# Experts' token split on ScalarE, token mixing with full 128-row tiles, and a new order of steps for the last head pair

## The diff under test

Four things change.

- The high parts of the experts' tokens are copied by ScalarE for all batches (before for batch 0 alone), and the step comes after `turn_p` of the first tile instead of ahead of it.
- The 64 unused rows of the short tile (`wt1h`, `wt1l`, `xh`, `xl`, tile index 4) are set to zero once, on VectorE in unit 0, and `first` multiplies all 128 rows.
- In the last pair, `scales` of the first two tiles is done ahead of the fourth tile's scores step, and `turn_scales` one tile earlier.
- At the end, `proj_out` of tile 1 comes behind the last values instead of ahead of them.

```diff
         if n < UNITS:
             steps.append(("norm_pooled", n))
+        if n == 0:
+            steps.append(("pads",))
...
         for i in range(ST):
+            if n == end and i == 2:
+                steps.append(("scales", n, 0, 2))
             if i + 1 < ST:
                 steps.append(("expert_scores", n, i + 1))
...
-            if i == 0:
-                steps += x
             if i == 1 and n:
                 steps += [("turn_scales", n - 1, z) for z in range(2)]
                 steps += [("expert_values", n - 1, 1), ("take_values", n - 1, 1)]
             steps += fill[i][1:]
             if n == end and i == 2:
-                steps.append(("scales", n, 0, 2))
+                steps.append(("turn_scales", n, 0))
             if n == end and i == 3:
-                steps += [("turn_scales", n, 0), ("expert_values", n, 0), ("normalize_end", 0)]
+                steps += [("expert_values", n, 0), ("normalize_end", 0)]
             steps.append(("turn_p", n, i))
+            if i == 0:
+                steps += x
...
-    steps += [("scales", end, 2, ST), ("proj_out", B - 1, 0), ("proj_out", B - 1, 1)]
-    steps += [("turn_scales", end, 1), ("expert_values", end, 1), ("normalize_end", 1)]
-    return steps + [("proj_out", B - 1, s) for s in range(2, ST)]
+    steps += [("scales", end, 2, ST), ("proj_out", B - 1, 0), ("turn_scales", end, 1)]
+    steps += [("expert_values", end, 1), ("normalize_end", 1)]
+    return steps + [("proj_out", B - 1, s) for s in range(1, ST)]
...
                     if b == 0:
                         pe.wait_ge(tok_lo, NTOK)
+                        pe.wait_ge(pads_set, 1)
                 for s in range(ST):
-                    n = rows(s)
-                    done = three(psum[:, t, 0:DM // 2], wt1h[0:n, s, cols], wt1l[0:n, s, cols],
-                                 xh[0:n, s, d], xl[0:n, s, d], s == 0, s == ST - 1)
+                    done = three(psum[:, t, 0:DM // 2], wt1h[:, s, cols], wt1l[:, s, cols],
+                                 xh[:, s, d], xl[:, s, d], s == 0, s == ST - 1)
...
             def split_x(b, k):          # ScalarE
-                if b == 0:
-                    if k == 0:
-                        act.wait_ge(*drained["ch2", S // CHUNK, MT - 1])
+                if k == 0:
+                    act.wait_ge(*drained["ch2", ((b + 1) * S - 1) // CHUNK, MT - 1])
+                    if b:
+                        act.wait_ge(pqk_done, 8 * b)
+                        act.wait_ge(pv_done, ST * b)
+                    else:
                         act.wait_ge(ch1_done, CT * NCHUNK)
-                    copy(uh[:, k, :], U[:, k, tokens(b)]).then_inc(xs_hi, 1)
+                copy(uh[:, k, :], U[:, k, tokens(b)]).then_inc(xs_hi, 1)
...
+            def pads():                 # VectorE
+
+                for t in (wt1h, wt1l, xh, xl):
+                    done = dve.memset(f32(t[LAST:P, ST - 1, :]), 0.0)
+                done.then_inc(pads_set, 1)
...
-            def split_x(b, k):          # VectorE
-                if b:
-                    if k == 0:
-                        dve.wait_ge(*drained["ch2", ((b + 1) * S - 1) // CHUNK, MT - 1])
-                        dve.wait_ge(pqk_done, 8 * b)
-                        dve.wait_ge(pv_done, ST * b)
-                    dve.tensor_copy(uh[:, k, :], U[:, k, tokens(b)]).then_inc(xs_hi, 1)
```

More of the change, by code:

```diff
@@ L415, in bass_attention_mixer_moe @@
         q_half, q_sum, k_sum, consts_done = (sem(x) for x in ("q_half", "q_sum", "k_sum", "consts_done"))
+        pads_set = sem("pads_set")
         p_zero, v_half, v_sum = sem("p_zero"), sem("v_half"), sem("v_sum")
@@ L1380, in proj_out @@
                                     ).then_inc(drained["proj_out", b, s][0], 1)
-            does = {"pool_k": pool_k, "consts": consts, "scores": scores, "exps": exps,
+            does = {"pool_k": pool_k, "consts": consts, "pads": pads, "scores": scores, "exps": exps,
                     "norm_local": norm_local, "norm_pooled": norm_pooled, "values": values,
@@ L1385, in _ @@
                     "wc2_weight": wc2_weight, "ch1": ch1, "ch2": ch2, "proj_weight": proj_weight,
-                    "out_weight": out_weight, "split_x": split_x, "proj_qk": proj_qk,
+                    "out_weight": out_weight, "proj_qk": proj_qk,
                     "proj_v": proj_v, "compare": compare, "choose": choose, "weigh": weigh,
```

## The computation

```python
# 1. attention, 8 heads of 64: pooled by 4 (softmax over 144 pooled keys), plus local |i-j| < 4
attn_out = repeat(softmax(scale * q_d @ k_d.T) @ v_d, 4) + softmax(where(local, scale * q @ k.T, -1e9)) @ v
# 2. mixing layer; w_tok1 is 576x256, w_tok2 256x576, w_ch1 512x1536, w_ch2 1536x512
h = relu(x.T @ w_tok1) @ w_tok2
u = x + h.T
x = u + relu(u @ w_ch1) @ w_ch2
# 3. four experts, head size 64, causal attention each, the two best by gate logits
logits = x @ w_gate                      # [B, S, 4]
w = softmax over the 2 largest logits
for e in range(4):
    a = softmax(causal(scale * (x @ wq[e]) @ (x @ wk[e]).T))
    out += (w where e is chosen) * (a @ (x @ wv[e]) @ wo[e])
```

## Where the time went without the edit

| | before |
|---|---|
| median of 3 runs (lowest to highest) | 728.09 us (725.47 to 729.5) |
| profiled execution, its own time | 721.51 us |
| its span | 719.5 us |
| mean granted TensorE clock | 0.979 |
| PE busy | 687.2 us (96%) |
| DVE / ACT / POOL busy | 303.6 / 221.8 / 171.2 us |
| chain that ended last | PE 89%, DVE 5%, issue 2% |

### One profiled run, no edit

One profiled execution on the slowest core, in us unless ns is written; L12 is line 12 of the kernel. 1 busy time (PEld: TensorE's weight loads), 2 busy tenths in 40 slices (PEclk: granted clock), 3 DMA queues, 4 the chain that ended last, 5 costly groups with the idle time before them and its releaser, 6 DMA issues.

```text
span 719.5 us, 15668 instructions
## 1 busy us (share of the span) xinstructions
PE 687.2 (96%) x6604; PEld 602.0 (84%) x6604; DVE 303.6 (42%) x668; ACT 221.8 (31%) x644; POOL 171.2 (24%) x206
## 2 busy tenths in 40 slices
PE   7799999999999999999999999999979989989996
PEld 3567888889999999999999999999838757857854
DVE  3567575745346126230220221212464464464452
ACT  2455454453223020120120210211434344344342
POOL 4677565632002004000000000040050250250120
PEclk8899999989999999999999999999989999999999
DMA  7775454322122000000000000000000010010011
GB/s 217 188 227 182 126 172 128 99 58 79 41 73 75 1 0 1 1 1 1 0 1 1 1 1 1 0 30 1 1 1 1 1 45 23 1 45 23 1 67 66
DMA packets 34916, 35.62 MB, mean 50 GB/s; under 512 B 2656, under 2 KB 24352, under 8 KB 34848
## 3 DMA queue, kind: packets, MB, share of 16 engines
q1 hardware_dynamic: 34848, 34.64, 15.7%
HBM read 29.91 MB, written 4.72 MB: 48 GB/s over the span
## 4 chain that ended last, share of the span: by engine, by line
PE 89%; DVE 5%; issue 2%; DMA 1%; SPq 1%; POOL 1%; ACT 0%; DVEq 0%; ACTq 0%; POOLq 0%
PE psum L648 81%; PE psum L869 3%; PE psum L748 1%; DVE uh L1256 1%; PE psum L713 1%; PE psum L700 1%; DMA v_rows<-v 1%; PE psum L708 1%; PE psum L897 1%; DVE ucl L1118 0%; SPq L573 0%; DVE pT L1323 0%; DVE U L1185 0%; DVE xl L1118 0%; DMA out<-outs 0%
## 5 line engine op out<-in xcount | busy, mean ns | idle before, releaser
L1025 ACT ACTIVATE hh<-psum 128x384 fp32r<-128x384 f32 x72 | 35.4, 492 | 235.3 <-PE psum L648 235.3
L648 PE MATMUL psum<-uch,wc1h 128*128 128x384 f32 x288 | 96.8, 336 | 0.0
L648 PE MATMUL psum<-ucl,wc1h 128*128 128x384 f32 x288 | 96.3, 334 | 0.0
L648 PE MATMUL psum<-uch,wc1l 128*128 128x384 f32 x288 | 96.3, 334 | 0.0
L648 PE MATMUL psum<-hh,wc2h 128*128 128x384 f32 x288 | 96.2, 334 | 0.0
L648 PE MATMUL psum<-hl,wc2h 128*128 128x384 f32 x288 | 96.2, 334 | 0.0
L648 PE MATMUL psum<-hh,wc2l 128*128 128x384 f32 x288 | 96.2, 334 | 0.0
L1202 DVE SCALAR_TENSOR_TENSOR hl<-psum,hh 128x384 fp32r<-128x384 f32 x72 | 40.1, 557 | 110.2 <-ACT hh L1025 110.2
L1237 DVE TENSOR_TENSOR U<-psum,U 128x384 f32<-128x384 f32 x24 | 13.4, 557 | 108.5 <-PE psum L648 108.5
L1059 ACT ACTIVATE p_e<-psum,nmx 128x128 f32<-128x128 f32 (+4 forms) x72 | 39.0, 546 | 54.7 <-DVE nmx L1312 54.7
L648 PEld LDWEIGHTS psum<-uch,wc1h 128*128 128x128 f32 x288 | 54.1, 188 | 0.3
(11 more groups left out here) (155 smaller groups left out, 1404.6 us busy)
## 6 DMA issues: line engine op xcount, KB each, us to landing
v_win<-v SPq DMA_DIRECT2D x64, 80.0 KB
k_in<-kT SPq DMA_DIRECT2D x16, 291.0 KB, 4.7
q_in<-qT SPq DMA_DIRECT2D x16, 288.0 KB, 3.4
v_rows<-v SPq DMA_DIRECT2D x32, 144.0 KB
out<-outs SPq DMA_DIRECT2D x16, 256.0 KB, 2.0
wc1l_raw<-w_ch SPq DMA_DIRECT2D x12, 256.0 KB, 3.4
wc2l_raw<-w_ch SPq DMA_DIRECT2D x12, 256.0 KB, 4.2
wpl_raw<-w_proj SPq DMA_DIRECT2D x4, 386.0 KB, 5.4
```

The source lines that it names most:

```text
L648: return pe.matmul(o, lhsT, rhs, start=first, stop=last, skip_group_check=True)
L1025: act.activation(hh[:, m, :], psum[:, bank["ch1", z, m], 0:CHUNK], ACT.Relu).then_inc(hh_done, 1)
```

## Expected

The prediction took TensorE to bound the kernel, so its idle times and stumbles count. Its terms, 10.7 us (pairs), 4.5 us (zero rows) and 1.9 us (tail), summed to 17 us saved; it forecast 711.5 us, range 706.5 to 717 us.

## Measured

The edit saved 2.6% of the run time.

| | before | after |
|---|---|---|
| median | 726.78 us (4 runs, 725.06 to 729.5) | 708.0 us (4 runs, 707.1 to 709.22) |
| ratio after to before, 95% interval | | 0.9741 (0.9713 to 0.977) |
| profiled execution, its own time / span | 721.51 / 719.5 us | 708.04 / 706.1 us |
| PE busy | 687.2 us | 685.4 us |
| DVE / ACT / POOL busy | 303.6 / 221.8 / 171.2 us | 292.5 / 227.9 / 170.1 us |

The medians are 18.8 us apart (16.7 to 20.9 us by the interval), the two profiled spans 13.4 us: the profiled execution of before was quicker than all four timed ones. The prediction said 711.5 us, 3.5 us above the 708.0 measured and inside its range of 706.5 to 717.

What follows compares the result with a forecast made beforehand.

Steps and rivals of the forecast that it cites:

- The waits and the clock in pairs 1, 3 and 5: Experts: TensorE's waits behind the token split (4.07 and 2 x 2.28 us) and 2.1 us of lower clock go: 10.7 us.
- That ScalarE has room there, and GpSimd's rests end in time: Experts: ScalarE's four copies take 2.7 us in 6.1 and 4.8 us idle; GpSimd's rests end shortly before the next projection.
- The zero rows, predicted at 4.5 us: Sixteen short tiles, channel mixing and attention units: 0.38 us each would give 6.1 us; 4.5 us taken, setting rows free.
- The tail, predicted at 1.9 us: Kernel's end: one output projection (1.4 us) fills TensorE's last wait of 1.77 us; earlier scales give perhaps 0.5 us.
- The way to the slower side: Three pairs: ScalarE's copies delay exponentials and turned scales, TensorE waits 2.7 us more in each, 730 us; chance of slower 0.01.

## Review

### Why the prediction was right

The kernel took 708.0 us where 711.5 us (706.5 to 717) was forecast. The main cause, stated outright: TensorE no longer waits for VectorE's turned tile behind four copies of the token split. That part alone, put into the kernel before, took it to 0.9851 of its time, 10.8 us (7.0 to 14.6) of the 18.8 us measured. The zero rows alone gave 0.9932, 4.9 us (2.8 to 7.1). The new order at the end gave 0.9 us by the trace, too little for the times to show. Together 16.6 us; with intervals this wide that doesn't differ from the 18.8 us measured (16.7 to 20.9).

- **The waits and the clock in pairs 1, 3 and 5, predicted at 10.7 us: right.** TensorE's waits of 8.6 us in all for VectorE's turned tile became 0.2 us, and the stretch from the first to the last projection on the split tokens went from 176.7 to 166.0 us, 10.7 us less (167.7 us with the split alone, in an execution whose clock fell a little in pair 1). That the two profiles give the forecast to 0.1 us is partly chance: with the pairs left as they were, two other profiled executions (the kernel before with the zero rows alone, and with the new tail alone) took 179.2 us for that stretch, 2.5 us more. In both the granted clock fell around a wait of 2.29 us too, in pair 5 and in pair 3, which the profile before didn't show. The prediction took the clock of one execution, in which it fell once. That may be where some of the 1.7 us lie by which the measured gain exceeds the forecast sum of 17.1 us, but no run isolates it, and the intervals don't need it.
- **That ScalarE has room there, and GpSimd's rests end in time: right.** ScalarE's exponentials followed the copies without idle time, and in pair 1 GpSimd's last rest ended 0.17 us before TensorE's first matmul on one (its spans are rough in the profile), and TensorE waited for none. With the engine changed but the copies left ahead of the turned tile, TensorE waited 2.44 us in pair 1 and 0.75 us in pairs 3 and 5. With the place changed but the copies on VectorE, it waited 2.93, 1.53 and 1.54 us, and the kernel took 716.54 us, 8.5 us more than with both (6.7 us by the ratios to before). Both halves of the move are needed: the gain comes from the engine and the order together.
- **The zero rows, predicted at 4.5 us: right, with 4.9 us measured (2.8 to 7.1).** In the channel mixing a product of 15 matmuls between two others went from 2.18 us to 1.80 us, the 0.38 us that the starts before had shown. In the attention units the gain of one product was 0.18 to 0.31 us, less, as forecast; all 16 come to 4.3 us in the traces. Setting the rows took VectorE 1.6 us near 14 us, and behind it VectorE still waited 0.54 us for TensorE, so they cost no time there. By the Trainium skill, "TensorEngine Tiling (Array Packing)", Key Properties, changing the tiling mode drains TensorE; it gives no time for it. That 64 rows count as another mode is my reading and not shown, but the trace fits: each step from 128 to 64 rows or back put the next two starts about 0.09 and 0.10 us later, and with full tiles both delays are gone. Twice as many rows multiplied cost nothing, since a start came 0.12 us behind the last either way.
- **The tail, predicted at 1.9 us: mis-sized, 0.9 us measured.** The term was a projection in the last wait (1.4 us) plus 0.5 us from the earlier scales. Without the earlier scales the stretch at the end took 47.8 us, with them 48.3 us, and before 49.2 us: the projection gave its 1.4 us, and the scales took 0.5 us back instead of giving them (one execution, though four with the earlier scales agree on 48.3 or 48.4 us). The prediction gave its 0.5 us no working. The wait for the turned scales stayed at 1.0 us one tile earlier, since ScalarE works in order and the earlier copy stood behind two exponentials; the wait for VectorE's turned tile behind it grew from 0.91 to 1.35 us.
- **The way to the slower side didn't come.** It had ScalarE's 2.7 us delay the exponentials and the turned scales. The four pieces took 2.4 us, and they ended about when VectorE's next maximum did, so that nothing behind them was late. The mechanism is real all the same: with the copies on VectorE in the same place it is what made the 6.0 us of waits.

The two profiles are only 13.4 us apart where the medians are 18.8: 1.8 us ahead of the experts, 10.7 us in the pairs and 0.9 us at the end. In the attention units the lower clock level comes and goes from one execution to the next. Four profiled kernels (the changed one and three variants of its experts' part) do the same work up to the experts; their mean granted clock in the first 60 us was 0.80, 0.83, 0.89 and 0.89, and their experts began at 491.8, 496.1, 489.6 and 489.0 us. With the zero rows alone they began at 490.4 us. Three kernels without the zero rows began them at 493.6, 498.1 and 498.4 us, so the profile before was the quickest of its kind there. The kernel before ranged from 717.89 to 735.4 us over the 22 runs beside the experiments. A single pair of profiles gives the sizes of single waits well, and the sum badly.

### What to carry to other kernels

When an engine stands between TensorE and a free PSUM bank, look at what lies ahead of the evacuation in that engine's queue: work that nobody needs at once belongs behind it, and on an engine whose next input isn't due yet. Moving it to another engine or to another place alone may only shift the wait; follow the queue of each engine one step further, to what comes behind the moved work. A short last tile that makes TensorE change its row count twice costs more than zero rows do, if the extra rows are free as they were here; starting a step earlier helps only if what stands ahead of it on each in-order engine is done.

### What the runs showed of the hardware

- **VectorE is slower beside GpSimd, ScalarE isn't.** The same copy of 128x576 on VectorE took 0.45 us at its shortest, before GpSimd had begun, 1.05 us in the median and 1.68 us at the longest beside GpSimd's subtractions; ScalarE took 0.68 us, beside them or not. The rows below have shortest, median and longest in ns, VectorE before and ScalarE after. A product of two SBUF inputs (`scw`, 128x640) on VectorE took 1.83 us beside them, and 0.82 us otherwise. The Trainium skill, "SBUF — State Buffer", "SBUF: two separate sides", says that GpSimd and VectorE share a port pair as an exclusive lock held for a whole instruction, VectorE only where its instruction runs in a mode with two ports or has two SBUF inputs, and that ScalarE never waits on it. The times of these operations agree; whether the copy runs in such a mode no run here shows.

```profile
L1256 DVE CAST uh<-U x12: 448/1050/1681, 526.8 to 636.3; 128x576 fp32r<-128x576 f32 x12
L937 ACT ACTIVATE uh<-U x16: 677/683/685, 467.4 to 625.4; 128x576 fp32r<-128x576 f32 x16
```

- **The clock falls after short waits too, and not in every execution.** It was at the lower level (1.2 GHz) after a wait of 4.07 us, and in some executions around waits of 2.29 us; the same wait of 2.28 us in another execution left it at 1.00. With the waits of pairs 1, 3 and 5 gone it stayed at 1.00 in the changed kernel's experts from 520 to 550 us, but the granted clock fell to 0.79 in pair 1 in the execution with the split alone, where TensorE had waited 1.25 and 0.19 us.
